# Two expert layers in one block: the second layer's first pass over expert 0 as a ninth slot of the first layer

**Profiler page.** How to read it: one execution, slowest core, us unless ns; L and a number is a source line. 1 busy time by engine, 2 the same in 40 slices (tenths; PEclk the granted TensorE clock), 3 DMA queues, 4 the chain that set the end, 5 groups by cost and what they waited for, 6 DMA issues and landing times. The chain is left out here.

```text
span 756.6 us, 16703 instructions
## 1 busy us (share of the span) xinstructions
PE 691.5 (91%) x5161; PEld 647.0 (86%) x5161; DVE 494.3 (65%) x1485; ACT 293.1 (39%) x764; POOL 405.4 (54%) x550
## 2 busy tenths in 40 slices
PE   0899999999547999999999999789999999999996
PEld 0799999999426898998999999549999999999996
DVE  5799999999566676867775543736463655546651
ACT  4322223222004554555535546206252544526430
POOL 8787878887107836575766766513241135142351
PEclk9999999999656999999999999789999999999998
DMA  8977667762564333444344543726534066071510
GB/s 275 236 187 198 187 182 186 194 180 66 161 184 143 114 95 118 131 151 134 95 128 120 168 135 110 232 67 231 173 96 146 14 213 215 20 224 50 179 38 21
DMA packets 99643, 109.60 MB, mean 145 GB/s; under 512 B 39053, under 2 KB 83726, under 8 KB 99568
## 3 DMA queue, kind: packets, MB, share of 16 engines
q1 hardware_dynamic: 88384, 84.27, 38.8%
q0 software_dynamic: 4080, 12.61, 5.1%
q10 hardware_dynamic: 7104, 11.80, 4.7%
HBM read 89.45 MB, written 20.02 MB: 145 GB/s over the span
## 5 line engine op out<-in xcount | busy, mean ns | idle before, releaser
L560 POOL TENSOR_TENSOR parts_w2l<-all_w,parts_w2h 128x320 fp32r<-128x320 f32 x128 | 111.5, 894 | 136.9 <-ACT parts_w2h L547 136.5
L620 DVE SCALAR_TENSOR_TENSOR l_hl<-bank,l_hh 128x384 fp32r<-128x384 f32 (+1 forms) x168 | 82.8, 494 | 108.5 <-ACT l_hh L616 107.8
L616 ACT ACTIVATE l_hh<-bank 128x384 fp32r<-128x384 f32 (+1 forms) x168 | 73.7, 439 | 166.3 <-PE bank L601 166.3
L597 PE MATMUL bank<-l_xh,parts_w1h 128*128 128x384 f32 x256 | 91.6, 358 | 3.4 <-DVE l_xh L590 1.6
L598 PE MATMUL bank<-l_xl,parts_w1h 128*128 128x384 f32 x256 | 87.1, 340 | 0.0
L599 PE MATMUL bank<-l_xh,parts_w1l 128*128 128x384 f32 x256 | 86.8, 339 | 0.0
L607 PE MATMUL bank<-parts_w2h,l_hh 128*128 128x320 f32 x232 | 74.6, 321 | 0.0
L608 PE MATMUL bank<-parts_w2l,l_hh 128*128 128x320 f32 x232 | 71.7, 309 | 0.0
L609 PE MATMUL bank<-parts_w2h,l_hl 128*128 128x320 f32 x232 | 71.6, 309 | 0.0
L1490 PE MATMUL bank<-parts_w2h,l_hh 128*128 128x320 f32 x192 | 65.8, 343 | 0.0
L554 POOL TENSOR_TENSOR parts_w1l<-all_w,parts_w1h 128x384 fp32r<-128x384 f32 x64 | 62.1, 1005 | 0.2
(11 more groups left out here) (255 smaller groups left out, 1811.3 us busy)
## 6 DMA issues: line engine op xcount, KB each, us to landing
all_w<-in_moe_w SPq DMA_DIRECT2D x16, 1024.0 KB, 5.4
all_w<-in_moe_w SPq DMA_DIRECT2D x10, 1280.0 KB, 6.4
all_w<-in_moe_w SPq DMA_DIRECT2D x32, 256.0 KB, 6.5
all_w<-in_moe_w ACTq DMA_DIRECT2D x6, 1280.0 KB, 7.7
att_kT<-in_kT SPq DMA_DIRECT2D x24, 256.0 KB, 2.8
att_qD<-in_qT SPq DMA_DIRECT2D x48, 128.0 KB, 3.1
att_qT<-in_qT SPq DMA_DIRECT2D x24, 256.0 KB, 3.1
rows<-tok_pad SPq DMA_DIRECT2D x8, 483.0 KB, 7.3
```

The lines of the kernel that those rows point to most:

```text
L560: ops.tensor_tensor(sh.w2l[:, r, p, :], sh.w2[:, p, :], sh.w2h[:, r, p, :].bitcast(FP), ALU.subtract).then_inc(sh.w2_low, 1)
L597: T.matmul(dst, sh.w1h[:, r, k, f], xh[:, k, :], start=k == 0, stop=False)
L616: return nc.scalar.activation(hh, src, ACT.Relu)
L620: return nc.vector.scalar_tensor_tensor(hl, src, 0.0, hh.bitcast(FP), ALU.max, ALU.subtract)
```

**Old kernel.**

| | before |
|---|---|
| median of 3 runs | 758.09 us (756.23 to 765.08) |
| profiled execution | 758.32 us, span 756.6 us |
| TensorE busy (share of the span) | 691.5 us (91%) |
| VectorE / ScalarE / GpSimd busy | 494.3 / 293.1 / 405.4 us |
| granted TensorE clock, 300 to 420 us | 1.00 |
| granted TensorE clock, 486 to 514 us | 0.81 |
| granted TensorE clock, 514 to 730 us | 1.00 |
| TensorE busy, 420 to 486 us | 58.75 of 66 us |
| one scatter of 128 rows, issue on GpSimd, mean | 998 ns |
| two row loads of successive 128-row blocks of expert 1 | 566.21 and 576.55 us |

**Task.**

```python
x = attn_out.transpose(0, 2, 1, 3).reshape(3072, 320)

# layer 1: cap = 384 per expert, pairs taken in order of their logit
for e in range(8):
    out1[assigned == e] = np.maximum(x[assigned == e] @ w1[e], 0) @ w2[e]

# layer 2: argmax, scaled by the softmax probability
logits = out1 @ w_gate2
expert = argmax(logits, 1)
for e in range(8):
    m = expert == e
    out[m] = gate[m, None] * (np.maximum(out1[m] @ w1_2[e], 0) @ w2_2[e])
```

**Modification.** Both layers are one block. The first pass of layer 2 over expert 0 becomes slot 8 of the same pipeline. It takes the rows that slots 0 to 6 have scattered to region 0; tokens of slot 7 for expert 0 are placed from row 384 on, so that they fall into the 128-row blocks behind it. Slot 7's outputs are routed during slot 8 as those of the other slots were, in one step for three tiles. The filler matmuls (`busy`) are gone. The rows of slot 8 are loaded when the scatters of slots 0 to 6 have landed, and are transposed in the down products of slot 7; those of expert 1 are loaded when all scatters have landed, and are transposed in the down products of slot 8.

```diff
-def routed_layer(nc, a, sh):
+def layers(nc, a, sh, out):
 # SyncE
                 load_w2(sp, sh, a["moe2_w2"][s])
-            for x in scattered:
-                sp.wait_ge(x, 16 * NT // 2)
-            load_rows(sp, raw[:, 0, :, :], sh.xs2[0:CAP, :], sh.first_in)
+                sp.wait_ge(scattered[0], 16 * CT * (NE // 2))
+                sp.wait_ge(scattered[1], 16 * CT * (NE // 2 - 1 + s))
+                sp.wait_ge(xT_psum, CT * (NE - 1 + 2 * s))
+                if s:
+                    sp.wait_ge(tagged, 1)
+                load_rows(sp, raw2, rows2(s), sh.first_in)
+            sp.wait_ge(bounds_ready, 1)
+            pad_end(sp, sh, 0, padded_0)
+            sp.wait_ge(padded_0, 16)
+            load_rows(sp, raw_r, sh.xs2[CAP:CAP + P, :], r_in)
 # GpSimd
+            low_w2(NE - 1, range(FT))
+            scatter(NE - 2, range(CT), NE - 2)
             low_w2(NE, range(FT))
-            for j in range(CT):
-                scatter(NE - 1, [j], NE - 1 + j)
-            for x in scattered:
-                pool.wait_ge(x, 16 * NT // 2)
+            scatter(NE - 1, range(CT), NE - 1)
 # VectorE
+                starts = region if e < NE - 1 else region_last
...
+            def last_starts():
+                dve.wait_ge(total_psum, 1)
+                V.tensor_scalar(region_last[:, 0:1], p_s[:, 64:65], -1.0, float(CAP), ALU.mult, ALU.add)
+                V.tensor_copy(region_last[:, 1:], region[:, 1:])
+                d()
+                V.tensor_scalar(region_last[:, 0:1], region_last[:, 0:1], 0.0, None, ALU.max).then_inc(last_ready, 1)
...
                 low_hidden(e, 5)
+                if e == NE - 1:
+                    route(e - 1, slice(0, CT), p_s[:, 0:CT * NE])
...
+            for f in range(FT):
+                dve.wait_ge(hh2_done, f + 2)
+                hidden_low(nc, hl[:, f, :], hh[:, f, :], up_bank(NE, f)[:, 0:CAP]).then_inc(h2_done, 1)
+                if f == 5:
+                    route(NE - 1, slice(0, CT), p_s[:, 0:CT * NE])
+            gates(NE - 1, NE - 1, slice(0, CT))
+            places(NE - 1, NE - 1, slice(0, CT), p_s[:, 32:32 + CT * NE])
+            low_w1(NE + 1, range(0, 2))
+            block_bounds()
 # TensorE, slot 7
+                    if f in (3, 4, 5) and e == NE - 1:
+                        logits_tile(e - 1, f - 3)
+                if e == NE - 1:
+                    ranks(e - 1)
...
+                        if e == NE - 1 and (j, f) == (0, 6):
+                            totals(e - 1)
+                        if e == NE - 1 and (j, f) in ((1, 6), (2, 1), (2, 4)):
+                            row_tile(e + 1, (j - 1) * (f + 2) // 3)
 # TensorE, between the layers
-            busy(2)
-            result(NE - 1, CT - 1)
-            busy(3)
-            last_ranks(1)
-            last_logits(CT - 1)
-            busy(8)
-            last_ranks(2)
-            busy(5)
-            pe.wait_ge(place_done, NE - 1 + CT)
-            T.matmul(p_s[:, 64:64 + NE], sh.ones_b[:, :], seen[:, :], start=True, stop=True).then_inc(total_psum, 1)
-            busy(30)
+            for f in range(FT):
+                if f == 0:
+                    pe.wait_ge(xT_done, CT * NE + CT)
+                pe.wait_ge(sh.w1_low, FT * NE + f + 1)
...
+                up_products(T, sh, up_bank(NE, f)[:, 0:CAP], 0, f, xh, xl).then_inc(up2_psum, 1)
+                if f < CT:
+                    result(NE - 1, f)
+                elif f < 2 * CT:
+                    logits_tile(NE - 1, f - CT)
+            ranks(NE - 1)
+            for j in range(CT):
...
+                    if (j, f) == (0, 5):
+                        totals(NE - 1)
+                    if (j, f) == (1, 6):
+                        row_tile2(1, 0, 0)
+                    if (j, f) == (2, 1):
+                        row_tile2(1, 1, 0)
+                    if (j, f) == (2, 3):
+                        row_tile2(1, 2, 0)
+                    if (j, f) == (2, 6):
+                        row_tile_r(0, 0, True)
...
+            blocks_left(pe, body)
```

More of the change, by code:

```diff
@@ L702, in routed_layer, with begin, blocks_left, tile @@
         scattered = [sem(f"scattered{i}") for i in range(2)]
-        block = ctx.enter_context(nc.Block())
+        last_ready, bounds_ready = sem("last_ready"), sem("bounds_ready")
+        sb2, sem2 = allocators(nc, ctx, "l2")
+        p_up, p_down = bank[2:6], bank[6:8]
+        raw2, raw_r = raw[:, 0, :, :], raw[:, 1, 0:1, :]
+        xh_r, xl_r = sb2("xh_r", [P, 3, P], FR), sb2("xl_r", [P, 2, P], FR)
+        tag, tag_r, tag_next = sb2("tag", [P, 2, CT, 2]), sb2("tag_r", [P, 1, 2]), sb2("tag_next", [P, 1, 2])
+        ids, ids_r = sb2("ids", [P, 2, CT], mybir.dt.uint32), sb2("ids_r", [P, 1], mybir.dt.uint32)
+        y2, y_r = sb2("y", [P, CT, DM]), sb2("y_r", [P, DM])
+        xT2_psum, xh2_done, xT2_done, up2_psum, hh2_done, h2_done, down2_psum, y2_done, tagged, stored = (
+            sem2(n) for n in "xT_psum xh_done xT_done up_psum hh_done h_done down_psum y_done tagged stored".split())
+        r_in, rT_psum, rh_done, rT_done, r_down, ry_done, r_taken, r_tagged, r_scattered, r_stored = (
+            sem2(n) for n in "r_in rT_psum rh_done rT_done r_down ry_done r_taken r_tagged r_scattered r_stored".split())
+        padded_0, padded2, carry = (sem2(n) for n in "padded_0 padded carry".split())
+        block = ctx.enter_context(nc.Block())
+        def begin(eng, *sems_):
+            for x in sems_:
+                eng.sem_inc(x, 1)
+        def blocks_left(eng, body):
+            eng.wait_ge(bounds_ready, 1)
+            end = eng.value_load(sh.bounds[0:1, 1:2], min_val=1, max_val=MAXB)
+            with eng.If(end > 1):
+                with eng.Fori(1, end) as n:
+                    body(n, n, 0, False)
+            for e in range(1, NE):
+                start = end
+                end = eng.value_load(sh.bounds[0:1, e + 1:e + 2], min_val=e + 1, max_val=MAXB)
+                body(start, 0, e, True)
+                with eng.If(end - start > 1):
+                    with eng.Fori(1, end - start) as n:
+                        body(start + n, n, e, False)
+        def tile(j):
+            return slice(j * P, (j + 1) * P)
+        def rows2(e):
+            return sh.xs2[e * REGION:e * REGION + CAP, :]
         def per_tile(x):
@@ L752, in _, with body @@
                 load_w2(sp, sh, a["moe2_w2"][s])
-            for x in scattered:
-                sp.wait_ge(x, 16 * NT // 2)
-            load_rows(sp, raw[:, 0, :, :], sh.xs2[0:CAP, :], sh.first_in)
+                sp.wait_ge(scattered[0], 16 * CT * (NE // 2))
[8 more added lines that the diff above has]
+            load_rows(sp, raw_r, sh.xs2[CAP:CAP + P, :], r_in)
+            sp.wait_ge(sh.first_in, 2 * RLOAD)
+            for i in range(1, NE):
+                pad_end(sp, sh, i, padded2)
+            sp.wait_ge(sh.w1_low, FT * (NE + 2))
+            load_w1(sp, sh, a["moe2_w1"][2])
+            def body(g, n, e, first):
+                if first and e == 1:
+                    sp.wait_ge(padded2, 16 * (NE - 1))
+                if first and e + 1 < NE:
+                    sp.wait_ge(xT2_psum, CT * e)
+                    sp.wait_ge(tagged, e + 1)
+                    load_rows(sp, raw2, rows2(e + 1), sh.first_in)
+                sp.wait_ge(rT_psum, g + 1)
+                sp.sem_inc(carry, 1)
+                sp.wait_ge(r_taken, g + 1)
+                sp.sem_inc(carry, 1)
+                load_rows(sp, raw_r, sh.xs2[bass.ds(n * P + (e * REGION + CAP), P), :], r_in)
+                if first and e + 2 < NE:
+                    sp.wait_ge(sh.w1_low, FT * (NE + e + 2))
+                    load_w1(sp, sh, a["moe2_w1"][e + 2])
+            blocks_left(sp, body)
         @block.gpsimd
@@ L782, in low_w2 @@
                     split_low_w2(nc, pool, nc.gpsimd, sh, s, s % 2, p)
+            begin(pool, r_stored)
+            sent = pool.alloc_register("l2_sent")
+            pool.reg_mov(sent, 0)
             gather(0)
             low_w1(0, range(FT))
-            for e in range(NE):
+            for e in range(NE - 1):
                 low_w2(e, range(0, 6))
-                if e + 1 < NE:
-                    gather(e + 1)
+                gather(e + 1)
                 low_w2(e, range(6, FT))
@@ L863, in _ @@
                         sides(e + 1)
[L864 to L867, removed]
-                        exps(e - 1, slice(0, CT))
-                    keep(e, 0)
+                    if e < NE - 1:
+                        high_w2(e, (f,))
+                    elif f < 2:
+                        high_w2(e, (4 + 2 * f, 5 + 2 * f))
+                    elif f == 6:
+                        exps(e - 1, slice(0, CT))
+                high_w1(e + 1, range(0, 3))
+                if e and e < NE - 1:
+                    exps(e - 1, slice(0, CT))
+                keep(e, 0)
+                if e < NE - 1:
                     high_w1(e + 1, range(3, 6))
@@ L888, in _, with row_tile2, next_rows @@
```

(144 more changed lines are left out.)

339 lines of the change are left out of this document (92 added, 247 removed).

**Outcome.** Slower: a run takes 0.74% more time than it did.

The changed kernel took 764.12 us (median of 20 runs, 762.68 to 772.15), the kernel before 757.8 us (20 runs). The ratio is 1.0074, 95% interval 1.0049 to 1.0099: about 0.7% slower, where a gain of 3 us was forecast. The profiled execution took 762.68 us, its span 761.0 us, 4.4 us more than the span before. A few executions of every kernel here take some 8 us longer than its others (4 of 20 before, 1 of 20 after); they widen the intervals.

The account below looks back on a forecast made before the run. TensorE was taken to set the time. Of 27.5 us removed, 3 us of remaining work, 16.5 us of waits and 5 us of low clock come back, leaving 3 us gained: 755 us, between 744 and 767.

Parts of the forecast that it names:

- What goes: At the layer boundary: TensorE's 5.1 us choice wait, 20.6 us gap and about 2 us of low-clock down products go, some 27.5 us.
- The chain that runs twice: Slots 7 and 8: places, scatters, row load and transposes are moved, not removed; TensorE waits about 5 us for rows in each.
- The waits for choice and total: TensorE's waits for the expert choice and the total, 2 us each, counted within the 16.5 us of waits.
- The clock in those slots: Slots 7 and 8: with the filler gone, waits for rows may lower TensorE's clock again, put at 5 us.
- the entry to the remaining blocks: Where TensorE enters the blocks after slot 8: a wait of 2.5 us, counted within the 16.5 us of waits.
- The strongest slower case: Both waits for rows lower the clock for 11 us each, costing 5.5 us twice, waits 2 us longer each: about 762 us.

**Why the prediction was wrong.**

**The outcome and its main cause.** Fusing the two layers' blocks made the kernel 0.7% slower (764.1 against 757.8 us), because the 20 us saved at the old boundary came back in full within the next two stages, and 3.9 us more came at the very end. The forecast was 3 us of gain. What it missed lies in two places. The stage behind slot 8, the 128-row block of expert 0, grew by 10.6 us where 2.5 had been allowed. The drain of GpSimd behind the last block grew by 3.9 us where nothing had been allowed. With what held up that stage removed the fused kernel took 753.9 us, and with the drain alone moved into idle time 758.4 us. Of the difference in the profiled executions, 4.4 us, 3.1 arose from slot 7's start to expert 1 (-20.4 to the up products of slot 8, +12.9 to the 128-row block, +10.6 in it), 3.9 at the end, and -2.6 elsewhere.

**What goes: right.** That the wait for the expert choice and the gap between the layers, some 27.5 us, would go held: the up products of the second layer begin 20.4 us sooner after slot 7's start, with the new wait for rows already counted.

**The chain that runs twice: right.** The chain is places, scatters to DRAM, load of the rows, transposes. The prediction said that TensorE would wait about 5 us for rows in each of slots 7 and 8, since rows come 15 us after the up products and are wanted at 9. In slot 7 they came after 13.6 and were wanted at 7.2, in slot 8 after 12.8 and 7.7; it waited 6.4 and 5.1 us. With both waits for rows taken away, in a kernel whose loads were otherwise in a good order, the time fell from 760.2 to 747.7 us, which is their price with the slow clock behind them. The waits for choice and total, another 4 us in the sum, were 0.2 us in the trace.

**The clock in those slots: right in kind.** Half clock was put at 5 us. It ran for 6.8 us at each of the two waits, with about 2 us lost each time. Filling both waits with matmuls gave nothing by itself (764.3 us), and about 2.3 us (757.9 against 760.2) once the next wait for rows had been removed.

**The step that failed: the entry to the remaining blocks, put at 2.5 us.** That stage became 10.6 us longer. The 128-row block of expert 0 took 21.5 us instead of 11.0, for two reasons that runs told apart.

First, the load of the next 128 rows, which are not even used with this data, came just behind 2.8 MB of expert 2's weights, one part issued by SyncE like the rows, one by ScalarE. The rows took 9.9 us to land and TensorE waited 3.3 us. With both parts of the weights behind the rows, these landed in 2.5 us and the kernel took 760.2 us, 3.9 less. The Trainium skill says in "DMA: Bandwidth & Descriptors", Queues, rings and completion order, that each of the 16 DMA engines consumes an issuer's descriptors in ring order; by that rule a small load starts behind a large one of its own issuer. The landings agree with it but do not single it out: before the change, with only ScalarE's part close ahead, the same load took 5.2 us, and after it ScalarE's queue had 91% of the DMA engines' time in the 3 us in which the rows were issued.

Second, two short waits at the entry, 1.25 and 0.5 us, went before a stretch of 17 us at half clock. With the order of loads mended and these two waits removed as well, the clock stayed at 1.00, the block took 11.1 us, and the kernel 753.9 us, 6.3 less. The prediction tied a fall of the clock to waits of 5 us only. The Trainium skill, "TensorE: Matmul & The Clock Gate", Part 1, has half rate as the default state, which activity lifts; the trace agrees in that the clock fell after waits and came back under work. It also shows that short waits were enough here: with both waits for rows and the first of the two at the entry filled, the one left, 1.3 us, was still followed by 13.7 us at half clock.

**What was missing: the drain of GpSimd, 3.9 us.** The sum had no term for it. Each block of the program ends with a drain of GpSimd, for which all engines wait. It took about 83 ns for each indirect DMA since the last drain. The kernel before, with a block for each layer, had two. One, of 4.0 us, stood at the boundary beside the load of rows and cost next to nothing there: it ended at 505.1 us, and the rows landed at 505.0. The other, at the end, took 2.4 us. The fused kernel has one, 6.4 us, behind everything. With one drain more, in GpSimd's idle time at the last expert, the changed kernel took 758.4 us, 5.7 less, and the kernel before, given the same, 754.8 us. The profile page does not count drains as busy; they show only when the span goes on after the last matmul and the last scatter.

**How the forecast came out.** By the predicted terms slots 7 and 8 should have gained 5.5 us; they gained 7.5. The block behind them then cost 8.1 us more than thought, and the drain 3.9; expert 1 to the last matmul was 2.1 us faster and the start 0.5 us, which no term had. That makes 4.4 us of loss in the profiled execution; over all runs the medians differ by 6.3 us. The strongest slower case that the prediction named, two low clocks of 11 us and waits 2 us longer each, was put at 762 us and was near in time by chance. By its own terms it adds up to 765 (6 us for the clock and 4 for the waits on top of 755), and it was not the cause: the clock was low for 6.8 us each time, and the waits were 1.4 and 0.1 us longer than the 5 us forecast.

**Open.** Why experts 1 to 7 ran 2.1 us faster wasn't tried: the up products of 384 columns took 336 instead of 339 ns each, and the layout of the buffers changed with the fusion. Nor was it tried why a wait of about 1 us is so costly at just that place. A wait of 1.7 us behind fillers in slot 7 left the clock at 1.00, and one of six executions with only the first of the two entry waits filled took 746.6 us at a higher mean clock. Which load of weights, SyncE's or ScalarE's, held up the rows is open too. The idea of the change can pay: with the drain moved, the waits filled, the loads reordered and the entry mended, the fused kernel took 746.2 us, ratio 0.9861 (0.9795 to 0.9927) to the kernel before. Of these only the drain was given to the kernel before, which then took 754.8 us.

**What to carry to other kernels.**

When a boundary between stages is fused away, follow the chain that it used to serialise (places, scatter, load, transposes) to where it will be waited for next, and then look at the first stage that follows: a wait filled there was worth nothing in this kernel while a later load of rows set the time. Issue a small load that is wanted soon ahead of large ones. Spend GpSimd's drain of its indirect DMAs in idle time, before the last of them, and judge a change to the blocks also by what stands behind the last matmul.

**What the runs showed of the hardware.**

- A drain of GpSimd at a block's end took 0.30, 2.44, 2.69, 3.99 and 6.37 us with 3, 29, 32, 48 and 77 indirect DMAs of 128 rows issued since the one before. Those put in between took 6.25 us with 74, 2.72 us with 26, and 5.15 us with 45, of which 1.4 us beside other work of GpSimd.
- A load of 160 KB of rows landed in 2.5 us ahead of the weights, in 5.2 us with ScalarE's 1280 KB 0.3 us and SyncE's 1536 KB 7 us ahead of it, and in 9.9 us with the two 4 and 3 us ahead.
- TensorE, busy for 16.39 of 17 us with narrow matmuls, had a mean granted clock of 0.60 after waits of 1.25 and 0.6 us at the entry of that stretch; with the two filled or moved away it stayed at 1.00.
- A copy of 128x2 numbers on VectorE took 2.1 us while GpSimd was at its splits and DMA issues, and 0.17 us where GpSimd was idle; the median of the 13 copies in that trace is 1.6 us, and the kernel before has one of 1.66 us. Its cause was not tested.
